# Second product of a dense layer by seven half-size products instead of eight, in a fused attention, expert and dense kernel

## The diff under test

The groups become 9 of 2 token blocks. Hidden blocks are taken in pairs (m and m + 8), so a step has a 2 by 2 arrangement of g blocks, and w_out rows of the pair in two halves of 256 columns are a 2 by 2 arrangement too. `up` makes both blocks of h (24 matmuls of 256 columns). GpSimd makes four sums of g blocks, ScalarE and VectorE split seven 128-column pieces instead of two blocks, and `down` runs 7 products of 3 matmuls each, 256 columns wide, in the place of 8. The seven sums in PSUM are put together once a group by one ScalarE copy and seven VectorE additions (`collect`). The sums of w_out are made once, in the first group, by VectorE (two pairs) and GpSimd (six), and kept. h has three PSUM buffers instead of two; TensorE runs `up` three steps ahead; all loops are unrolled; the token rows are gathered group by group into one buffer.

```diff
-GT = 3
+GT = 2
 G = GT * P
 GROUPS = T // GT
-KF = F2 // P
+KP = F2 // P // 2
+HALF_D = D // 2
+DEPTH = 3
+LAST_PAIR = GROUPS * KP
...
+G21, G11, G22, G12, S1, S2, S3, S4 = range(8)
+W11, T1, W21, W22, T3, T2, T4 = range(7)
+W12 = T1
+PRODUCTS = ((G11, W11, 0, 0), (G12, W21, 0, 1), (S3, T3, 1, 0), (S2, T2, 1, 1), (G22, T4, 2, 0), (S1, T1, 2, 1),
+            (S4, W22, 3, 0))
+POSTS = 7
+BANK_FREE = (2, 3, 6, 7)
...
+            def up(step):
+                g, m = pair_of(step)
+                if step >= DEPTH:
+                    pe.wait_ge(g_done, step - DEPTH + 1)
+                for c in range(DC):
+                    if m == 0 and c % 2 == 0:
+                        pe.wait_ge(y_split, 2 * g + c // 2 + 1)
+                    for k in range(2):
+                        f = m + k * KP
+                        cols = slice(f * P, (f + 1) * P)
+                        for h, (w, y) in enumerate(((wi_hi, y_hi), (wi_hi, y_lo), (wi_lo, y_hi))):
+                            op = nc.tensor.matmul(hd_ps[step % DEPTH][:, k * G:(k + 1) * G], w[:, c, cols], y[:, c, :],
+                                                  start=c == 0 and k == 0 and h == 0, stop=c == DC - 1 and h == 2,
+                                                  skip_group_check=True)
+                op.then_inc(h_ready, 1)
+            def down(step):
+                g, m = pair_of(step)
+                r = step % 2
+                pe.wait_ge(glo_done, step + 1)
+                if g == 0:
+                    pe.wait_ge(wo_split, m + 1)
+                for a, w, bank, side in PRODUCTS:
+                    if m == 0 and g > 0 and side == 0:
+                        pe.wait_ge(post_step, POSTS * (g - 1) + BANK_FREE[bank])
+                    terms = ((g_hi[r][:, a - 1, :], wo_hi[m]), (g_hi[r][:, a - 1, :], wo_lo[m]), (g_lo[r][:, a, :], wo_hi[m]))
+                    for h, (rows, cols) in enumerate(terms):
+                        op = nc.tensor.matmul(m_ps[:, bank, side, :], rows, cols[:, w, :],
+                                              start=m == 0 and side == 0 and h == 0, stop=m == KP - 1 and h == 2,
+                                              skip_group_check=True)
+                op.then_inc(g_used, 1)
+            turn_y(0, 0)
+            turn_y(0, 1)
+            for step in range(DEPTH):
+                up(step)
+            for step in range(LAST_PAIR):
+                g, m = pair_of(step)
+                if step + DEPTH < LAST_PAIR:
+                    if m == KP - DEPTH:
+                        turn_y(g + 1, 1)
+                    up(step + DEPTH)
+                    if m == KP - DEPTH - 1 and g + 1 < GROUPS:
+                        turn_y(g + 1, 0)
+                down(step)
...
+            def read_h(step):
+                h = hd_ps[step % DEPTH][:]
+                p = curve[step % 2][:]
+                act.wait_ge(h_ready, step + 1)
+                if step > 0:
+                    act.wait_ge(curve_step, STEPS * step)
+                nc.scalar.activation(mag[:], h, ACT.Abs).then_inc(mag_done, 1)
+                nc.scalar.activation(tanh[:], h, ACT.Tanh)
+                if step > 1:
+                    act.wait_ge(g_done, step - 1)
+                act.wait_ge(mag_done, step + 1)
+                nc.scalar.activation(p, mag[:], ACT.Square, scale=BEND_SCALE, bias=bend_bias[:]).then_inc(bend_done, 1)
+                nc.scalar.activation(mag[:], mag[:], ACT.Relu, bias=end_bias[:]).then_inc(large_done, 1)
+            def split_g(step):
+                r = step % 2
+                act.wait_ge(s_done, step + 1)
+                if step > 1:
+                    act.wait_ge(g_used, step - 1)
+                nc.scalar.activation(g_hi[r][:], g_raw[r][:, 1:8, :], ACT.Identity).then_inc(ghi_done, 1)
+            def split_w(m):
+                act.wait_ge(*((wo_sum, m + 1) if m < EARLY else (wo_tail, m + 1 - EARLY)))
+                nc.scalar.activation(wo_hi[m][:], wo_raw[m][:], ACT.Identity).then_inc(wo_hi_done, 1)
+            def copy_m1(g):
+                act.wait_ge(g_used, (g + 1) * KP)
+                if g > 0:
+                    act.wait_ge(o_stored, 16 * g)
+                nc.scalar.activation(o_sb[:, 1, 0:HALF_D], m_ps[:, 0, 0, :], ACT.Identity).then_inc(m1_copied, 1)
...
+            split_y(0, 0)
+            split_y(0, 1)
+            for m in range(EARLY):
+                split_w(m)
+            read_h(0)
+            read_h(1)
+            split_g(0)
...
+            for step in range(LAST_PAIR):
+                g, m = pair_of(step)
+                if g + 1 < GROUPS and m == KP - DEPTH:
+                    split_y(g + 1, 1)
+                if m == 0 and g > 0:
+                    copy_m1(g - 1)
+                if step + 2 < LAST_PAIR:
+                    read_h(step + 2)
+                if step + 1 < LAST_PAIR:
+                    split_g(step + 1)
+                if g == 0 and m + EARLY < KP:
+                    split_w(m + EARLY)
+                if g + 1 < GROUPS:
+                    if m == 2:
+                        gate_y(g + 1)
+                    if m == KP - DEPTH - 1:
+                        split_y(g + 1, 0)
...
+            def combine(step):
+                g = g_raw[step % 2]
+                done = 3 * step
+                pool.wait_ge(g_done, step + 1)
+                nc.gpsimd.tensor_tensor(g[:, S1, :], g[:, G21, :], g[:, G22, :], ALU.add).then_inc(sum_step, 1)
+                nc.gpsimd.tensor_tensor(g[:, S3, :], g[:, G11, :], g[:, G21, :], ALU.subtract).then_inc(sum_step, 1)
+                pool.wait_ge(sum_step, done + 1)
+                nc.gpsimd.tensor_tensor(g[:, S2, :], g[:, S1, :], g[:, G11, :], ALU.subtract).then_inc(sum_step, 1)
+                pool.wait_ge(sum_step, done + 3)
+                nc.gpsimd.tensor_tensor(g[:, S4, :], g[:, G12, :], g[:, S2, :], ALU.subtract).then_inc(s_done, 1)
+            def sum_w(m):
+                w = wo_raw[m]
+                done = 3 * (m - EARLY)
+                pool.wait_ge(wo_in[m], 16)
+                nc.gpsimd.tensor_tensor(w[:, T3, :], w[:, W22, :], w[:, W12, :], ALU.subtract).then_inc(tail_step, 1)
+                pool.wait_ge(tail_step, done + 1)
+                nc.gpsimd.tensor_tensor(w[:, T1, :], w[:, W12, :], w[:, W11, :], ALU.subtract).then_inc(tail_step, 1)
+                pool.wait_ge(tail_step, done + 2)
+                nc.gpsimd.tensor_tensor(w[:, T2, :], w[:, W22, :], w[:, T1, :], ALU.subtract).then_inc(tail_step, 1)
+                pool.wait_ge(tail_step, done + 3)
+                nc.gpsimd.tensor_tensor(w[:, T4, :], w[:, W21, :], w[:, T2, :], ALU.subtract).then_inc(wo_tail, 1)
...
+            gather(0)
+            sum_w(2)
+            combine(0)
+            sum_w(3)
+            combine(1)
+            gather(1)
+            for step in range(LAST_PAIR - 2):
+                g, m = pair_of(step)
+                if g == 0 and m + 4 < KP:
+                    sum_w(m + 4)
+                combine(step + 2)
+                if m == 0 and 0 < g < GROUPS - 1:
+                    gather(g + 1)
...
+            def bend_h(step):
+                r = step % 2
+                p, h = curve[r][:], hd_ps[step % DEPTH][:]
+                dve.wait_ge(bend_done, step + 1)
+                nc.vector.scalar_tensor_tensor(p, p, BEND_SHIFT, p, ALU.add, ALU.mult).then_inc(curve_step, 1)
+                dve.wait_ge(curve_step, step * STEPS + 1)
+                nc.vector.scalar_tensor_tensor(p, p, 1.0, h, ALU.add, ALU.mult).then_inc(curve_step, 1)
+                dve.wait_ge(large_done, step + 1)
+                dve.wait_ge(curve_step, step * STEPS + 2)
 
                 nc.vector.memset(pause[:], 0.0)
+                nc.vector.copy_predicated(p, mag[:].bitcast(U32), tanh[:]).then_inc(curve_step, 1)
+            def take_g(step):
+                r = step % 2
+                dve.wait_ge(curve_step, step * STEPS + 3)
+                if step > 1:
+                    dve.wait_ge(g_used, step - 1)
+                nc.vector.tensor_tensor(g_raw[r][:, 0:4, :].rearrange("p k t -> p (k t)"), hd_ps[step % DEPTH][:],
+                                        curve[r][:], ALU.subtract).then_inc(g_done, 1)
+            def split_lo(step):
+                r = step % 2
+                dve.wait_ge(ghi_done, step + 1)
+                nc.vector.tensor_tensor(g_lo[r][:, 1:8, :], g_raw[r][:, 1:8, :], g_hi[r][:].bitcast(F32),
                                         ALU.subtract).then_inc(glo_done, 1)
 
+            def split_y(g, half):
+                dve.wait_ge(yhi_done, 2 * g + half + 1)
+                at = slice(2 * half, 2 * half + 2)
+                nc.vector.tensor_tensor(y_lo[:, at, :], turned(g, half), y_hi[:, at, :].bitcast(F32),
+                                        ALU.subtract).then_inc(y_split, 1)
...
+            def split_w(m):
+                dve.wait_ge(wo_hi_done, m + 1)
```

(204 more changed lines are left out.)

112 lines of the change are left out of this document (10 added, 102 removed).

## What the kernel has to compute

```python
attn_out = attention(rope(q), rope(k), v)       # (4, 8, 576, 64)
x = attn_out.transpose(0, 2, 1, 3).reshape(2304, 512)
x = top_1_of_8_experts(x, w1, w2)               # relu between, D 512, F 1024
# the dense stage, which the change touches: w_in (512, 2048), w_out (2048, 512)
h = x @ w_in
g = h - np.tanh(h)
out = (g @ w_out).astype(np.float32)
```

## Baseline

| what | value |
|---|---|
| measured time, median of 3 | 1067.39 us |
| span of the profiled execution | 1065.1 us |
| TensorE busy, whole span | 993.9 us (93%) |
| VectorE / ScalarE busy, whole span | 600.5 / 579.8 us |
| window 850 to 900 us: TensorE, VectorE, ScalarE busy | 50.00 / 32.78 / 30.68 us |
| granted TensorE clock in that window | 1.00 |
| last matmul of w_out ends | 1058.3 us |

### One profiled run, no edit

How to read it: one execution, slowest core, us unless ns; L and a number is a source line. 1 busy time by engine, 2 the same in 40 slices (tenths; PEclk the granted TensorE clock), 3 DMA queues, 4 the chain that set the end, 5 groups by cost and what they waited for, 6 DMA issues and landing times. The chain is left out here.

```text
span 1065.1 us, 18709 instructions
## 1 busy us (share of the span) xinstructions
PE 993.9 (93%) x5688; PEld 881.4 (83%) x5689; DVE 600.5 (56%) x1206; ACT 579.8 (54%) x1274; POOL 422.6 (40%) x227
## 2 busy tenths in 40 slices
PE   2999999999998799999999959999999999999996
PEld 2889899899997678888888747889988889898985
DVE  5667777777777841111111117776576666666664
ACT  2677777777776542222222226665566565656553
POOL 1998878788710259489966011210000000000000
PEclk9999999999999899999999979999999999999999
DMA  8767565575732464324431023320000000000001
GB/s 244 190 192 199 171 171 162 169 187 172 252 103 70 175 216 165 119 100 138 156 102 40 23 79 94 118 81 16 2 30 0 0 30 0 30 0 0 30 1 30
DMA packets 57204, 108.02 MB, mean 101 GB/s; under 512 B 18240, under 2 KB 23872, under 8 KB 54848
## 3 DMA queue, kind: packets, MB, share of 16 engines
q1 hardware_dynamic: 50368, 89.93, 28.5%
q0 software_dynamic: 3440, 11.27, 3.4%
q10 hardware_dynamic: 3344, 6.13, 1.6%
HBM read 61.89 MB, written 17.03 MB: 74 GB/s over the span
## 5 line engine op out<-in xcount | busy, mean ns | idle before, releaser
L1685 PE MATMUL hd_ps<-y_hi,w_hi 128*128 128x384 f32 x384 | 132.1, 344 | 7.5 <-DVE g_sb L1856 6.7
L1754 ACT ACTIVATE mag<-hd_ps 128x384 f32<-128x384 f32 x96 | 47.3, 493 | 151.5 <-PE hd_ps L1685 149.1
L1685 PE MATMUL hd_ps<-y_lo,w_hi 128*128 128x384 f32 x384 | 129.7, 338 | 0.0
L1685 PE MATMUL hd_ps<-y_hi,w_lo 128*128 128x384 f32 x384 | 129.6, 337 | 0.0
L1040 DVE TENSOR_REDUCE neg_max<-ps 128x1 f32<-128x576 f32 x144 | 108.1, 751 | 30.1 <-PE ps L586 27.5
L1056 DVE TENSOR_TENSOR pt_lo<-ps,pt_hi 128x512 fp32r<-128x512 f32 x144 | 99.3, 690 | 42.6 <-ACT pt_hi L803 40.9
L803 ACT ACTIVATE pt_hi<-ps 128x512 fp32r<-128x512 f32 x144 | 87.0, 604 | 59.3 <-PE ps L633 57.9
L1703 PE MATMUL o_ps<-w_hi,g_hi 128*128 128x512 f32 x288 | 114.6, 398 | 2.2 <-DVE g_lo L1865 2.2
L1865 DVE TENSOR_TENSOR g_lo<-g_sb,g_hi 128x384 fp32r<-128x384 f32 x96 | 53.6, 558 | 111.7 <-ACT g_hi L1769 111.0
L1703 PE MATMUL o_ps<-w_lo,g_hi 128*128 128x512 f32 x288 | 114.1, 396 | 0.0
L1703 PE MATMUL o_ps<-w_hi,g_lo 128*128 128x512 f32 x288 | 113.6, 394 | 0.0
(11 more groups left out here) (231 smaller groups left out, 2360.3 us busy)
## 6 DMA issues: line engine op xcount, KB each, us to landing
k_st<-qk_split SPq DMA_DIRECT2D x64, 288.0 KB, 4.3
raw_qk<-in_qk SPq DMA_DIRECT2D x14, 1152.0 KB, 5.2
w_stage<-in_w SPq DMA_DIRECT2D x28, 512.0 KB, 3.4
q_st<-qk_split SPq DMA_DIRECT2D x60, 144.0 KB, 3.3
y_rows<-y_row ACTq DMA_DIRECT2D x20, 256.0 KB
raw_v<-in_v SPq DMA_DIRECT2D x32, 128.0 KB, 2.2
w_stage<-in_w_in SPq DMA_DIRECT2D x8, 512.0 KB, 3.6
token_rows<-in_w_out SPq DMA_DIRECT2D x16, 256.0 KB, 2.8
```

What stands on the lines that cost most here:

```text
L1685: op = nc.tensor.matmul(hd_ps[f % 2][:, 0:G], w[:, c, cols], y[:, c, :], start=c == 0 and h == 0, stop=c == DC - 1 and h == 2)
L1754: nc.scalar.activation(mag[r][:], hd_ps[r][:, 0:G], ACT.Abs).then_inc(mag_done, 1)
```

## A guess before measuring

TensorE was taken to bound the dense stage. Minus 11 (steps), minus 3 (unrolling), plus 3 (first group), plus 2 (start) and plus 4 (end) made about minus 5 to minus 7: 1061 us, between 1049 and 1080.

## On the chip

Change in run time: +1.0%.

| what | before | after |
|---|---|---|
| measured time, median | 1067.95 us (4 runs) | 1078.5 us (4 runs, 1077.47 to 1081.05) |
| ratio, 95% interval | 1 | 1.0102 [1.0088, 1.0116] |
| span of the profiled execution | 1065.1 us | 1076.3 us |
| TensorE / GpSimd busy | 993.9 / 422.6 us | 978.8 / 614.9 us |
| waits of TensorE from 640 us to the end | 8.9 us | 36.9 us |

The account below looks back on a forecast made before the run.

Parts of the forecast that it names:

- TensorE bounds the steady groups, at 5.4 us a step: Dense stage, steady groups: TensorE stays the bound, with 45 matmuls of 256 columns a step at 0.12 us each, 5.4 us.
- The forecast gain of 11 us for 72 steps: Dense stage: TensorE's 72 steps take 389 us where the 96 hidden blocks before cost 400 us, 11 us less.
- The chain through GpSimd stays under TensorE's step, so it costs nothing in the steady groups: Dense stage, steady groups: subtraction, four GpSimd sums, splits and handovers take about 4.8 us, just under TensorE's 5.4.
- The first group costs 3 us more than before: First group: splitting w_out makes six steps 6.7 us each, about 8 us over TensorE, where before lost about 5.
- The sizes of GpSimd's operations: Sums of g on GpSimd, four a step: about 0.42 us each, estimated down from 1.73 us for 704 elements.
- The start, 2 us, and the end, 3 to 4 us: Start waits 2 us for sums of w_out before y's first split; end's longer last chain and seven additions cost 3 to 4.
- The seven additions fit in the slack: End of each steady group: collect, about 3.5 us of VectorE once a group, fits in the slack under TensorE.
- Unrolling gives back some 3 us: Loops of the dense stage: unrolling them should give back some 3 us of small gaps.
- The case named for the other side: Chain through GpSimd runs at 5.9 us, not 4.8, and collect adds to every group: about 1085 us; chance of slower 0.28.

## Looking back

### Why the prediction was wrong

**The main cause.** The seven-product scheme put work between g and its product that cost more than the eighth product gave back. With all of the regrouping kept and the scheme alone undone (eight products, no sums) the kernel took 1050.1 us; with the scheme it took 1078.5 us, and before the change 1067.4 to 1068.4 (medians of several sets of runs). So the scheme lost 28 us and the regrouping won 17. Within the scheme the four sums of g on GpSimd weigh most: with those alone left out the kernel took 1045.6 us, 33 less. The preparation of w_out comes next: with GpSimd's sums and the splits of six of its eight pairs left out, it took 1060.6 us, 18 less. The two overlap in the first group, so they don't add up.

In what follows, a step makes and uses one pair of blocks of h and g, a group has 8 steps, and the steady groups are the six between the first two and the last.

**TensorE bounds the steady groups, at 5.4 us a step: wrong, with the right gain by luck.** TensorE's own step was shorter than forecast: matmuls of 256 columns followed each other at 0.114 us for h and 0.118 us for the products, and a step took 5.22 us. The scheme's own gain is the step without it, 5.49 us, less 5.22: 0.27 us, or 2.2 us in a group of 8 steps. But a group took 45.2 us on average (45.0 in five of the six), where the same TensorE work took 43.0 us when the sums of g were left out. The forecast gain of 11 us for 72 steps was met by the steady part, 11.5 us, only because two misses cancel: TensorE's steps were quicker than forecast, and a stall that the forecast did not have took the difference.

**The chain through GpSimd stays under TensorE's step, so it costs nothing in the steady groups: the step that failed.** The chain from one subtraction that makes g to the next was put at 4.8 us, under TensorE's 5.4. It took 5.37 us wherever nothing else lengthened it, over TensorE's 5.22; the miss is in the four GpSimd sums, 2.6 us from the first start to the last end where 1.7 was forecast. The splits of 896 elements took 0.95 us on ScalarE and 1.09 on VectorE, as put (scaled in proportion to the 384-element rows they would have been 1.22 and 1.30). So VectorE fell behind TensorE until TensorE had to wait for it. Where that wait falls is set by the order of work: ScalarE and VectorE take theirs in order, so while ScalarE waits for the last GpSimd sum, the split of the next y, the token rows that enter the stage, waits too, though its transposes are done. In the trace they ended at 871.5 us, y was split from 873.8, and TensorE waited 1.8 us for its one transpose buffer, 1.7 to 1.8 us in every steady group. With the sums of g left out that wait was gone and the steady group fell from 45.2 to 43.0 us. With the scheme undone it was gone as well, and the group took 45.2 us with the eighth product in it: in the steady groups the scheme's saving was lost. How much of the 1.8 us is the long chain, and how much the place of the split of y behind it, no run separates; leaving out the sums removes both.

**The first group costs 3 us more than before: the same step, and the one with the largest error.** It cost 13.5 us more: 17.1 over a steady group, where 8 was forecast, and 3.6 before the change, where 5 was assumed. A step was put at 6.7 us, the chain with VectorE's split of 1,792 elements of w_out in it, with the GpSimd sums of w_out running beside it for nothing. In the trace a step took 8.2 us or more from the second on, and GpSimd had no gap from 655 to 687 us. With GpSimd's sums of w_out left out a step still took 7.6 to 7.9 us, the group was still 11.5 us over a steady one and the kernel took 1072.6 us: the chain by itself was longer than forecast, and the sums of w_out were not for nothing beside it. With the splits left out and the sums kept the kernel took 1069.8 us. Chain and GpSimd were limits close to each other.

**The sizes of GpSimd's operations.** A 128-element sum was put at 0.42 us, and took 0.45 us when nothing stood in its way, but 0.55 to 0.65 on average for three of the four. The 256-element sums took 0.73 us at the start, 2.9 us for the four of a pair, and from 640 to 680 us 5.0 us on average. They run into VectorE: a sum that began at 673.97 us took 2.40 us while VectorE worked on a subtraction of 1,792 elements with both inputs in SBUF, and that subtraction took 2.33 us, where the later ones, beside an idle GpSimd, took 2.02. Beside VectorE operations that read one input from PSUM the 128-element sums kept 0.45 us. The Trainium skill, "SBUF — State Buffer", section "Who interferes with whom", says that GpSimd and VectorE share one pair of SBUF ports as an exclusive lock, and that a VectorE instruction with two SBUF inputs contends for it with a GpSimd instruction that reads SBUF; the trace agrees, with 0.73, 1.46 and 2.40 us for one and the same sum.

**The clock.** It was not in the forecast. After TensorE's wait of 8.2 us from 684 us on, the granted clock was 0.68 on average over 690 to 700 us, and its matmuls started every 0.21 us instead of 0.115, the lower level of 1.2 GHz. The next 24 matmuls took 4.43 us in the place of 2.90. Three such stretches lie from the first group to the start of the third, behind waits of 4.4, 8.2 and 2.2 us, with 1.5 to 1.7 us each by estimate, near 5 us together; a fourth, behind the wait of 2.6 us in the last group, begins at 1061.6 us. The mean granted clock of the whole trace fell from 0.988 to 0.965, but about half of that is a stretch from 20.5 us on, long before the stage, in which TensorE did as much as in the trace of before (18.1 against 18.0 us busy from 20 to 42 us); with the scheme undone it was 0.983, without a low stretch inside the dense stage.

**The start, 2 us, and the end, 3 to 4 us.** The start cost nothing: the first transposes began at 630.2 us in both, as the sums of w_out on VectorE were done at 629.7 us, before y had come. The end cost 7.5 us, twice what was forecast: 6.5 in the last group, where no more products of h fill the time and the last three steps wait 5.2 us for the low part of g, and 1.0 behind the last matmul. With the sums of g left out that wait was 1.5 us.

**The seven additions fit in the slack: not so.** No wait of TensorE names them, but the chain that sets the pace had no slack. The step that holds them took 6.36 us instead of 5.37 in the steady groups. With the sums of g left out it took 6.36 us too, but the next step then took 4.16 and made it up; with the sums it took 5.09. No run leaves out the additions alone.

**Unrolling gives back some 3 us: not measured alone.** It is part of the regrouping, which gained 17 us as a whole.

**The case named for the other side**, 1085 us through a chain over GpSimd of 5.9 us in every step, with the seven additions added to every group, had the right mechanism and a wrong size: the chain was longer than TensorE's step, but at 5.37 us, and the loss came in the first group (13.5 us), the second (1.9) and the last (6.5). Its price does not follow from its terms either: 72 steps of 5.9 us are 36 us more than the 389 us forecast, which would be about 1097 us.

### What to carry to other kernels

A change that takes work from the bounding engine and gives it to others needs a margin in their chain, and is to be judged also by what the others' instructions wait for in order. Here a chain put at 4.8 us took 5.37, and the step that it had to stay under was 5.22. Then look for what stands behind the new wait in the same queue: another place for the split of y, or a second transpose buffer, would be the next thing to try; no run here tried either. Saving an eighth of one product was worth 0.27 us a step here, so four small dependent sums on GpSimd had to be free, and they were not. Add up one-time preparation engine by engine in the stage in which it runs: with 5.0 us a step of GpSimd and 2 us of VectorE added, that group had a new bound, 8.2 us a step.

### What the runs showed of the hardware beyond the forecast

- GpSimd and VectorE exclude each other on instructions with two SBUF inputs: a 256-element sum on GpSimd took 0.73, 1.46 or 2.40 us, by what VectorE ran. It is felt on both sides: a predicated copy of 512 elements on VectorE took 0.89 us on average with GpSimd's sums, 0.79 without those of g and 0.76 without any.
- Matmuls of 256 columns started every 0.114 to 0.118 us where those of 384 took 0.175 and those of 512 0.231 to 0.234, so cutting a matmul narrower cost nothing to speak of: 24 of 256 columns took 2.73 us, and 16 of 384 at 0.175 would be 2.80.
- The same preparation, cut in two, gave 5.9 and 8.7 us when one half was left out and 17.9 us when both were: two limits that close together are found only by the run that takes both.
